# A rational activation's denominator: ScalarE's Ln and Exp with a Newton step in place of VectorE's reciprocal

**Profiler page.** How to read it: one execution, slowest core, us unless ns; L and a number is a source line. 1 busy time by engine, 2 the same in 40 slices (tenths; PEclk the granted TensorE clock), 3 DMA queues, 4 the chain that set the end, 5 groups by cost and what they waited for, 6 DMA issues and landing times.

```text
span 594.7 us, 8972 instructions
## 1 busy us (share of the span) xinstructions
PE 581.2 (98%) x3024; PEld 484.5 (81%) x3024; DVE 381.7 (64%) x372; ACT 251.2 (42%) x419; POOL 328.2 (55%) x281
## 2 busy tenths in 40 slices
PE   5899999999999999999999999999999999999997
PEld 4799888888888888888888888888888888888885
DVE  4577453434453343454342899988898889898985
ACT  2445210111021101210112767767866766776664
POOL 2400599990000000068888679986677677767673
PEclk9799999999999999999999999999999999999999
DMA  9978433331000000013333000000100000100001
GB/s 187 168 171 167 130 106 106 105 106 35 0 0 0 0 0 0 0 53 94 100 93 105 32 19 0 1 1 1 71 0 0 0 0 0 72 0 1 1 2 71
DMA packets 63336, 29.70 MB, mean 50 GB/s; under 512 B 41296, under 2 KB 57680, under 8 KB 63312
## 3 DMA queue, kind: packets, MB, share of 16 engines
q1 hardware_dynamic: 60960, 29.38, 19.3%
q10 hardware_dynamic: 2352, 0.01, 0.2%
HBM read 26.24 MB, written 3.15 MB: 49 GB/s over the span
## 4 chain that ended last, share of the span: by engine, by line
PE 95%; DMA 2%; DVE 1%; SPq 1%; ACT 0%; issue 0%; POOL 0%; POOLq 0%; DVEq 0%
PE bank L776 42%; PE bank L715 15%; PE bank L718 15%; PE bank L719 15%; PE bank L698 2%; PE bank L664 2%; PE bank L653 2%; PE bank L690 2%; DMA vt<-in_v 1%; DMA raw_q<-in_q 1%; PE bank L678 1%; SPq L176 0%; DVE bank L539 0%; SPq L181 0%; POOL num L619 0%
## 5 line engine op out<-in xcount | busy, mean ns | idle before, releaser
L511 DVE RECIPROCAL bank<-bank 128x512 f32<-128x512 f32 x47 | 158.2, 3366 | 1.6
L589 POOL TENSOR_TENSOR w_low<-staged,zero 128x512 f32 x40 | 41.7, 1042 | 179.3 <-PE bank L776 125.9
L311 ACT ACTIVATE g_hi<-bank 128x512 fp32r<-128x512 f32 x48 | 28.8, 599 | 218.7 <-PE bank L776 215.6
L715 PE MATMUL bank<-x_hi,w_low 128*128 (+1 forms) x240 | 93.7, 390 | 0.3 <-DVE x_lo L418 0.3
L718 PE MATMUL bank<-x_lo,w_low 128*128 (+1 forms) x240 | 93.4, 389 | 0.0
L719 PE MATMUL bank<-x_hi,w_low 128*128 (+1 forms) x240 | 93.4, 389 | 0.0
L460 DVE TENSOR_TENSOR g_lo<-bank,g_hi 128x512 fp32r<-128x512 f32 x48 | 33.2, 692 | 89.2 <-ACT g_hi L311 89.2
L624 POOL TENSOR_TENSOR g_lo<-g,g_hi 128x512 fp32r<-128x512 f32 x47 | 60.7, 1292 | 35.4 <-ACT g_hi L311 35.4
L776 PE MATMUL bank<-g_hi,w_low 128*128 128x512 f32 x240 | 78.7, 389 | 0.0
L612 POOL TENSOR_TENSOR upper<-upper,hsq 128x512 f32<-128x512 f32 x48 | 62.1, 1294 | 29.5 <-ACT upper L343 29.2
L776 PE MATMUL bank<-w_low,g_hi 128*128 128x512 f32 x240 | 73.8, 389 | 0.0
(11 more groups left out here) (73 smaller groups left out, 1018.5 us busy)
## 6 DMA issues: line engine op xcount, KB each, us to landing
staged<-in_moe_w_in SPq DMA_DIRECT2D x32, 256.0 KB, 2.6
staged<-in_moe_w_out SPq DMA_DIRECT2D x32, 256.0 KB, 2.6
raw_q<-in_q SPq DMA_DIRECT2D x12, 256.0 KB, 4.2
raw_k<-in_k SPq DMA_DIRECT2D x12, 256.0 KB, 4.5
vt<-in_v SPq DMA_DIRECT2D x12, 256.0 KB, 3.1
out<-staged SPq DMA_DIRECT2D x12, 256.0 KB, 2.2
alpha_sb<-in_moe_alpha ACTq DMA_DIRECT2D x1, 8.0 KB, 4.3
token_decay<-in_decay SPq DMA_DIRECT2D x1, 8.0 KB, 1.6
```

What stands on the lines that cost most here:

```text
L511: nc.vector.reciprocal(den[:, :], den[:, :]).then_inc(dve_t, 1)
L589: pool.tensor_tensor(hi, src, zero[:, :].unsqueeze(1).to_broadcast([P, 1, HB]), ALU.add).then_inc(w_hi_made, 1)
L715: mm = nc.tensor.matmul(ps, hi, xh, start=kc == 0, stop=False)
```

**Starting point.**

- time, median of 3 runs: 595.29 us (594.94 to 596.13)
- profiled execution: time, span: 596.44 us, 594.7 us
- mean granted TensorE clock: 0.994 of full speed
- TensorE busy: 581.2 us (98%)
- VectorE busy: 381.7 us (64%), of it the 47 full reciprocals 158.2 us, 3366 ns each
- GpSimd busy: 328.2 us (55%)
- ScalarE busy: 251.2 us (42%)
- last step's reciprocal, two halves: 1.77 and 1.76 us

**Computes.**

```python
def _moe2_ref(x, w_in, w_out, a, b):
    h = x @ w_in
    h2 = h * h
    h3 = h2 * h
    P = a[0] + a[1] * h + a[2] * h2 + a[3] * h3
    Q = 1.0 + np.abs(b[0]) * np.abs(h) + np.abs(b[1]) * h2
    g = P / (Q + 1e-06)
    return (g @ w_out).astype(np.float32)
```

**Modification.** The denominator Q is no longer given to VectorE's reciprocal. ScalarE computes guess = exp(-ln(Q)) in two activations, and VectorE refines it with r' = (Q r - 2) r. This has the opposite sign of 1/Q, so the four coefficients a are negated once beforehand. The addition of 1 + 1e-6 goes from an activation of its own into the bias of Ln and the scalar of VectorE's first operation, so one activation per step is gone. In ScalarE's order of a step, Ln and Exp stand last.

```diff
@@ scalar, once, ahead of the MLPs
+            nc.scalar.activation(a_sb[:, :], a_sb[:, :], ACT.Copy, scale=-1.0).then_inc(b1_made, 1)
+            act.wait_ge(b1_made, 2)
@@ scalar, h_parts, every step
                 nc.scalar.activation(babs[:, :], ps, ACT.Abs, scale=b_sb[:, 0:1]
                                      ).then_inc(babs_made, 1)
-                act.wait_ge(babs_made, n - STEPS1 + 1)
-                nc.scalar.activation(babs[:, :], babs[:, :], ACT.Identity, bias=one_eps[:, 0:1]
-                                     ).then_inc(hw_ready, 1)
                 if tile is not None:
                     x2_hi(tile)
                 g_round(n - 1, f - 1, g_ps[(f - 1) % 2] if first else g)
                 nc.scalar.activation(num[:, f % 2, :], ps, ACT.Identity, scale=a_sb[:, 1:2],
                                      bias=a_sb[:, 0:1]).then_inc(h_read, 1)
+                act.wait_ge(q_made, n - STEPS1 + 1)
+                nc.scalar.activation(guess[:, :], den[:, :], ACT.Ln, bias=one_eps[:, 0:1]
+                                     ).then_inc(logged, 1)
+                act.wait_ge(logged, n - STEPS1 + 1)
+                nc.scalar.activation(guess[:, :], guess[:, :], ACT.Exp, scale=-1.0
+                                     ).then_inc(guessed, 1)
@@ vector
+            def newton(d, r, done):
+
+                nc.vector.scalar_tensor_tensor(out=d, in0=d, scalar=1.0 + 1e-6, in1=r, op0=ALU.add,
+                                               op1=ALU.mult).then_inc(residue, 1)
+                dve.wait_ge(residue, done)
+                nc.vector.scalar_tensor_tensor(out=d, in0=d, scalar=2.0, in1=r, op0=ALU.subtract,
+                                               op1=ALU.mult).then_inc(dve_t, 1)
+
             def quotient(n, f):
 
                 m = n - STEPS1
-                dve.wait_ge(hw_ready, m + 1)
+                dve.wait_ge(babs_made, m + 1)
                 nc.vector.scalar_tensor_tensor(out=den[:, :], in0=hsq[:, :], scalar=b1_abs[:, 0:1],
                                                in1=babs[:, :], op0=ALU.mult, op1=ALU.add
                                                ).then_inc(q_made, 1)
-                dve.wait_ge(q_made, m + 1)
-                nc.vector.reciprocal(den[:, :], den[:, :]).then_inc(dve_t, 1)
+                dve.wait_ge(guessed, m + 1)
+                newton(den[:, :], guess[:, :], m + 1)
@@ vector, last step
-            dve.wait_ge(q_made, STEPS2)
+            dve.wait_ge(guessed, STEPS2)
             for half in range(2):
                 part = token_half(half)
-                nc.vector.reciprocal(den[:, part], den[:, part]).then_inc(dve_t, 1)
+                newton(den[:, part], guess[:, part], STEPS2 + half)
```

More of the change, by code:

```diff
@@ L91, in build @@
         g = sb("g", [P, TT])
+        guess = sb("guess", [P, TT])
         alpha_sb = sb("alpha_sb", [P, NF])
@@ L150, in build @@
         h_read = sem("h_read")
-        hw_ready = sem("hw_ready")
         upper_made = sem("upper_made")
@@ L155, in build @@
         q_made = sem("q_made")
+        logged = sem("logged")
+        guessed = sem("guessed")
+        residue = sem("residue")
         p_half = sem("p_half")
@@ L529, in _ @@
                 quotient(STEPS - NF + f, f)
-            dve.wait_ge(hw_ready, STEPS2)
+            dve.wait_ge(babs_made, STEPS2)
             nc.vector.scalar_tensor_tensor(out=den[:, :], in0=hsq[:, :], scalar=b1_abs[:, 0:1],
```

**Effect.** Slower: a run takes 18.1% more time than it did.

The changed kernel takes 702.57 us (median of 4 runs, 701.28 to 704.34) against 595.12 us for the kernel before, measured beside it: a ratio of 1.181, 95% interval 1.179 to 1.183, 107.5 us more. (Ratios and intervals are worked out from all runs of the two kernels, so a ratio can differ by about 0.001 from the quotient of the medians.) The profiled execution of the changed kernel spans 702.6 us at a mean granted clock of 0.973.

The account below looks back on a forecast made before the run. With two table loads per step, ScalarE's ring of 7.56 us was to outlast TensorE's 5.44 us step in the second MLP: 595.3 + 102 (48 steps) - 0.6, about 697 us, range 594.4 to 722 us.

Parts of the forecast that it names:

- The ring: Second MLP, each step: Exp, two VectorE operations, quotient, g_hi, numerator's part, Ln, Exp again; 4.99 us without loads, fitting in TensorE's 5.44.
- the likelier case: Second MLP: Ln and Exp come from different tables, two loads per step inside the ring, 7.56 us; chance 0.55.
- 2.12 us: Second MLP, each step: the ring with two loads, 7.56 us, over TensorE's step of 5.44 us.
- The tile borders: Two borders, one-table case: row evacuations come 1.4 us later and hold the sums' banks 0.75 us past the next product; 596.2 us.
- the case with one table: Second MLP: one table serves Ln and Exp, the ring stays under TensorE's step; 594.7 us, or 596.2 with late evacuations.
- The end: After the last step: two reciprocal halves, 1.77 us each, become four short operations, giving back about 0.6 us.

**Why the prediction was right.**

**The main cause.** The kernel went from 595 to 703 us because ScalarE reloaded its table of functions twice in every step of the second MLP, once for Ln and once for Exp: 96 loads of 1.283 us, where the kernel before had one in all. With a single instruction added, which loads the set of functions that holds both ahead of the attention, the loads in the steps vanished and the time was 597.4 us. Beside the 596.0 us of the kernel before, that is a ratio of 1.002 where the change had 1.181: all but 1.4 of the 107 us were gone.

**Removing the reciprocal would pay nothing while TensorE is busy: right.** A step took 5.44 us, all of it TensorE's 24 matmuls, and VectorE's 3.37 us of reciprocal lay inside. With the reciprocal taken out of the kernel before, and nothing in its place, the time was 595.4 against 596.3 us, a ratio of 0.9997 with an interval from 0.998 to 1.001.

**The ring and its length: right.** I had added up a closed ring, a chain of operations of which each waits for the one before it and the first for the last of the step before: from Exp over two VectorE operations, the quotient, g_hi and the numerator's part to Ln and back to Exp. It came to 4.99 us without loads and 7.56 with two. The step measured 7.46 us, and the ring without loads 4.77, in the few steps of the kernel with one set in which TensorE did not hold it up. What I had taken from like operations was near: Ln 0.69 us for the 0.76 I put in, the Newton operations 0.70 for 0.76, Exp 0.63 for 0.63. The short gaps between engines and the overlap of neighbouring activations, both left out, about cancelled: in the ring of 4.77 us the lengths of the seven operations add up to 4.80, the numerator's part starts 0.10 us before g_hi ends, and VectorE's first operation 0.03 us after Exp ends. Without loads in the steps a step fell back to TensorE's 5.44 us, and with one load put back it was 6.19.

**Which table serves Ln and Exp: the likelier case came, and it was no more than that.** That the two functions would be served from different tables I gave a chance of 0.55; the trace before held neither function and could not show it. The range I gave, 594 to 722 us, took in both cases, so that the time fell into it says little. One set does serve both: with it loaded by name, Ln and Exp ran in all 48 steps without another load. But the changed kernel did not get by with one load: the trace has two a step. Why they were chosen so is not shown. The length I took for a load from the trace before, 1.28 us, held: the mean of the 96 is 1283 ns. ScalarE idled 0.02 us ahead of a load and 0.01 us behind it.

**The number, 697 us for a measured 702.6: near, by terms that partly cancelled.** I multiplied 2.12 us by 48 steps for 102 us; measured were 2.02 us in 47 intervals, 95 us. So 7 us too many were counted there. Against them, about 12 us were missing or had the wrong sign. Some 2 of them lie in the intervals at the hand-over from the first MLP, mostly in the four evacuations that ScalarE makes there, and the rest in two terms:

- The tile borders. I had thought of them only for the case with one table. With the loads, each inner border costs 3.9 us more than two plain steps: 1.9 for four evacuations on ScalarE, which now has hardly any idle time in a step (0.52 us), and 1.9 to 2.0 because TensorE idled 7.2 us at the first border and 9.0 at the second for those banks and then ran its next 12 matmuls at a granted clock of 0.50, 0.43 us apart instead of 0.23, so that ScalarE waited for it. An estimate from these rows: at 0.23 us apart the 12 matmuls at the first border, begun at 469.68 us, would have been issued by 472.4, ahead of the end of ScalarE's work on |b0 h| at 472.8, so the late start alone would hardly have made it wait. With the evacuations moved to VectorE and the loads kept, the kernel took 696.3 us, 6.3 less.
- The end. I counted 0.6 us back because the two halves of the reciprocal become shorter operations; how it comes to 0.6 I did not work out. The stretch from the last square to the end became 2.0 us longer, since the last Ln and Exp with their 2.57 us of loads stand ahead of the first half. With one set loaded in advance it was no longer and no shorter than before (14.6 for 14.7 us). There was little to win: in the kernel before, the quotient's first half had to wait 0.95 us for GpSimd's numerator and began 6.12 us behind the last square; with one set it began 6.29 us behind it, since Ln and Exp stand behind g_hi, which waits 0.96 us for TensorE to free its buffer.

For the case of one set I had forecast 594.7 to 596.2 us beside 595.3, at most 0.9 us more; the kernel with that set loaded by name took 1.4 us more than the kernel before, 1.0 of it in TensorE's waits at the two borders.

**What I did not see: a second bound just under the ring.** ScalarE's own work in a step is 6.87 us with the loads. With the numerator's part put ahead of g_hi, loads kept, the step was 6.87 us and the kernel 674.3; with the Newton step taken out, 1.46 us of the ring, it was the same 6.87 us and 675.8. Of the 107 us only some 28 went with the ring through VectorE. The other 79 stayed: 67 of them are ScalarE's own work in 47 intervals (6.87 us for TensorE's 5.44), the rest mostly the borders, the hand-over and the end.

**What to carry to other kernels.**

Before a new function goes into a loop on ScalarE, find out which set serves it and all others of that loop; where one set has them all, load it by name ahead of the loop (597.4 us here, for 702.6 without), and look in the profile for a count of table loads that goes with the steps (96 here for 48 steps). Work taken from an engine that was not the bottleneck brought nothing here (3.37 of a step's 5.44 us at VectorE; 595.4 us without the reciprocal, 596.3 with it), while the work that replaced it closed a ring across engines that did set the pace (7.46 us): add up such a ring and the target engine's own work, each against the bottleneck's step. Once another engine sets the pace, look whether its rare duties, such as the evacuations at a tile's end, have come onto the critical path too (1.9 us a border here), and look at the granted clock behind the waits that they cause: TensorE, idle 7.2 us for them, ran its next product at a granted clock of 0.50, in 5.3 us instead of 2.7.

**What the hardware showed that I had not expected.**

- A load of the set that was already in place took as long as the loads of the changed kernel: 1283 ns each in the kernel that repeated it in every step, and 1283 ns there.
- The load between the numerator's part and Ln, two activations that overlap without it, cost that overlap too: without it, Ln started 0.66 us after the numerator's part; with it, the load itself began only 0.78 us after it and Ln 1.29 us later, so it added about 0.1 us beyond its own duration. Between Ln and Exp, where Exp waits for Ln's result anyway, nothing was added: Exp started 0.71 us after Ln without a load, and with one the load began 0.71 us after Ln. Together that is the 2.7 us between the ring of 4.77 us without loads and that of 7.46 with two.
- At the inner borders of the changed kernel the granted clock fell to 0.50 during 7.2 and 9.0 us of idling, and at the first the second product behind it, 12 matmuls, took 5.3 us instead of 2.7 (from 469.68 to 474.97 us).
- A granted clock of 0.50 came with shorter idling too: behind 2.83 us in the kernel with the evacuations on VectorE (466 to 468 us), and in plain steps with pauses of 1.5 to 1.8 us just ahead of the first border of the changed kernel (458.4 to 461.7 us); behind other pauses like these (1.73 us each at 521 and 529 us) it stayed at 1.00. In the two places with 0.50 no other engine's work waited for TensorE, and it cost at most the 0.1 us of that border.
